# Attention and two MLPs on one core: values, extra transposes and transposes of probabilities in one TensorE block

### What is the reference?

```python
def _attn_ref(q, k, v, n_global, n_local):          # B 2, H 8, S 768, D 64; 8 global keys, 96 local
    scores = scale * np.matmul(q, k.transpose(0, 1, 3, 2))
    is_global = pos[None, :] < int(n_global)
    is_local = (rel >= 0) & (rel < int(n_local))
    keep = is_global | is_local
    bias = -slopes[:, None, None] * dist[None, :, :]
    scores = np.where(keep, scores + bias, -1000000000.0)
    a = np.exp(scores - np.max(scores, axis=-1, keepdims=True))
    a = a / (np.sum(a, axis=-1, keepdims=True) + 1e-09)
    return np.matmul(a, v)

def _moe_ref(x, g_ln, w_ch1, w_ch2):                # 1536 rows, 512 -> 2048 -> 512
    xn = (x - mu) / np.sqrt(var + 1e-06) * g_ln
    return x + np.maximum(xn @ w_ch1, 0.0) @ w_ch2

def _moe2_ref(x, w_tok1, w_tok2, w_ch1, w_ch2):     # token mix 768 -> 256 -> 768, then 512 -> 1536 -> 512
    h = np.maximum(xt @ w_tok1, 0.0) @ w_tok2
    u = x + h.transpose(0, 2, 1)
    return u + np.maximum(u @ w_ch1, 0.0) @ w_ch2
```

### What does the change do?

In rounds 1 and later TensorE does the values of step g - 1, the extra transpose of g - 1 and the probabilities of g in one block behind `hidden1(r)` (in round 1, ahead of it). The extra transposes of these rounds are written to S_BANK instead of T_BANK, so they wait until the scores of g have been read, and the next scores wait until they have been read. Tile k(n+1) is turned at the first step of a tile instead of the third, and q(n+2) at the fourth instead of q(n+1) at the first. ScalarE and VectorE do the ReLU of the round before the copies of the extra transpose.

```diff
@@ -151,7 +151,7 @@
 
         def e_bank(g):
 
-            return (3, H_BANK)[alone_extras.index(g) % 2] if g < ALONE else T_BANK
+            return (3, H_BANK)[alone_extras.index(g) % 2] if g < ALONE else S_BANK
 
         def slot_of(u):
 
@@ -176,7 +176,7 @@
             n, j = g // PAIRS, g % PAIRS
             if g >= ALONE:
 
-                kind, n = (("q", n + 1), ("x", n - 1), ("k", n + 1), ("", 0))[j]
+                kind, n = (("k", n + 1), ("x", n - 1), ("", 0), ("q", n + 2))[j]
             elif 1 <= g < PAIRS:
                 kind, n = {1: ("q", 1), 3: ("q", 2)}.get(g, ("", 0))
             elif g == ALONE - 1:
@@ -572,6 +572,9 @@
                 if last >= 0:
 
                     pe.wait_ge(biased, last + 1)
+                if g > ALONE + 1:
+
+                    wait_extra(g - 2)
                 first = n % T == 0
                 w = P if first else W
                 for a in range(2):
@@ -583,9 +586,7 @@
             def turn_probs(g):
 
                 pe.wait_ge(probs_ready, g + 1)
-                if g > ALONE:
-                    wait_extra(g - 1)
-                elif g >= 2:
+                if g >= 2:
 
                     pe.wait_ge(probsT_ready, g - 1)
                 m = 1 if (g // PAIRS) % T == 0 else 2
@@ -711,27 +712,28 @@
                     turn_probs(g)
                     scores(g + 1)
                     hidden1(r)
-                    values(g)
                     continue
+                if 1 < r < ROUNDS:
+                    hidden1(r)
+                if g - 1 < STEPS:
+                    values(g - 1)
+                if g - 1 < STEPS + PAIRS:
+                    if g > STEPS:
+                        wait_extra(g - 2)
+                    elif extra_of(g - 1)[0]:
+
+                        pe.wait_ge(biased, g + 1)
+                    extra(g - 1)
+                if g < STEPS:
+                    turn_probs(g)
                 if r == 1:
-
-                    turn_probs(g)
-                if r < ROUNDS:
                     hidden1(r)
-                if r > 1 and g < STEPS:
-                    turn_probs(g)
                 if r >= 1:
                     outward1(r - 1, range(CT // 2))
                 if g + 1 < STEPS:
                     scores(g + 1)
                 if r >= 1:
                     outward1(r - 1, range(CT // 2, CT))
-                if g < STEPS:
-                    values(g)
-                if g < STEPS + PAIRS:
-                    if g >= STEPS:
-                        wait_extra(g - 1)
-                    extra(g)
 
             def turn_xc(L, n0, j):
 
@@ -966,14 +968,16 @@
                     split_hi(next(units))
             for r in range(ROUNDS):
                 g = ALONE + r
-                extra(g - 1)
-                if g % PAIRS == 0 and g < STEPS:
-                    patch_v(g // PAIRS - 1)
                 if r == 0:
 
+                    extra(g - 1)
                     copy_turned(g)
                     exponents(g + 1)
                 relu_hi(r)
+                if g % PAIRS == 0 and g < STEPS:
+                    patch_v(g // PAIRS - 1)
+                if r:
+                    extra(g - 1)
                 if 0 < r < STEPS - ALONE:
                     copy_turned(g)
                 for _ in range(splits_in(r)):
@@ -1290,16 +1294,19 @@
                     extra(e)
             for r in range(ROUNDS):
                 g = ALONE + r
-                extra(g - 1)
+                if r == 0:
+
+                    extra(g - 1)
+                    add_bias(g + 1)
+                relu_lo(r)
+                if r:
+                    extra(g - 1)
                 if g % PAIRS == 0 and g <= STEPS:
                     finish_tile(g // PAIRS - 1)
-                    center_tile(g // PAIRS - 1)
-                if r == 0:
-
-                    add_bias(g + 1)
-                relu_lo(r)
                 if 0 < r < STEPS - ALONE - 1:
                     add_bias(g + 1)
+                if g % PAIRS == 0 and g <= STEPS:
+                    center_tile(g // PAIRS - 1)
                 if r % NF1 == 3:
                     scale_of(r // NF1)
                 if r and r % NF1 == 0:
```

### What does the profiler show before the change?

The page is one execution under the profiler, slowest core; times in us unless marked ns, Lnnn a source line. Parts: engine busy times, 40 slices in busy tenths (PEclk is TensorE's granted clock), DMA queues, the critical chain, the costliest instruction groups (busy, mean ns, idle before and its releaser), DMA issues.

```text
span 639.4 us, 8566 instructions
## 1 busy us (share of the span) xinstructions
PE 618.9 (97%) x3168; PEld 522.7 (82%) x3168; DVE 227.3 (36%) x528; ACT 246.4 (39%) x551; POOL 183.8 (29%) x181
## 2 busy tenths in 40 slices
PE   2999999999999999999999999999999999999997
PEld 2889788888888888888888888788888888888886
DVE  6388635343435343423231111863122212221112
ACT  2789565545454645443454444511011111111110
POOL 4234234353434343333777766500000000000000
PEclk9999999999999999999999999999999999999999
DMA  6443443332333232223455445100000100010001
GB/s 132 100 116 88 107 120 99 84 99 83 99 83 101 81 104 66 73 72 84 128 142 146 144 144 143 60 0 1 1 0 1 66 0 0 0 66 1 1 0 66
DMA packets 81589, 46.38 MB, mean 73 GB/s; under 512 B 39952, under 2 KB 72208, under 8 KB 81552
## 3 DMA queue, kind: packets, MB, share of 16 engines
q1 hardware_dynamic: 81552, 45.89, 26.1%
HBM read 42.73 MB, written 3.15 MB: 72 GB/s over the span
## 4 chain that ended last, share of the span: by engine, by line
PE 90%; DVE 4%; ACT 2%; issue 2%; DMA 1%; POOL 1%; DVEq 0%; SPq 0%; ACTq 0%
PE ps L524 27%; PE ps L526 26%; PE ps L525 26%; PE ps L616 4%; PE ps L594 3%; ACT probs L879 1%; PE ps L743 1%; PE ps L534 1%; PE ps L546 1%; PE ps L540 1%; POOL w_lo_a L475 1%; DVE probs L1163 1%; DMA limits<-in_n_local 1%; DMA stage<-in_moe_w_ch 0%; DVE qT_lo L1173 0%
## 5 line engine op out<-in xcount | busy, mean ns | idle before, releaser
L475 POOL TENSOR_TENSOR w_lo_a<-stage,w_hi_a 128x512 fp32r<-128x512 f32 x94 | 121.9, 1317 | 199.7 <-ACT w_hi_a L845 199.7
L524 PE MATMUL ps<-xT_hi,w_hi_a 128*128 128x512 f32 (+1 forms) x240 | 96.5, 402 | 0.9 <-DVE xT_lo L1227 0.5
L524 PE MATMUL ps<-w_hi_a,hT_hi 128*128 128x512 f32 x232 | 94.0, 405 | 0.0
L526 PE MATMUL ps<-xT_hi,w_lo_a 128*128 128x512 f32 (+1 forms) x240 | 93.8, 391 | 0.0
L525 PE MATMUL ps<-xT_lo,w_hi_a 128*128 128x512 f32 (+1 forms) x240 | 93.4, 389 | 0.0
L526 PE MATMUL ps<-w_hi_a,hT_lo 128*128 128x512 f32 x232 | 90.8, 392 | 0.0
L525 PE MATMUL ps<-w_lo_a,hT_hi 128*128 128x512 f32 x232 | 90.6, 390 | 0.0
L999 ACT ACTIVATE hT_hi<-ps 128x512 fp32r<-128x512 f32 x36 | 21.5, 598 | 170.2 <-PE ps L526 170.2
L1324 DVE SCALAR_TENSOR_TENSOR hT_lo<-ps,hT_hi 128x512 fp32r<-128x512 f32 x36 | 24.9, 692 | 149.4 <-ACT hT_hi L999 149.4
L1242 DVE SCALAR_TENSOR_TENSOR hT_lo<-ps,hT_hi 128x512 fp32r<-128x512 f32 x48 | 33.2, 691 | 120.7 <-ACT hT_hi L915 120.7
L915 ACT ACTIVATE hT_hi<-ps 128x512 fp32r<-128x512 f32 x48 | 28.7, 598 | 113.5 <-PE ps L526 113.5
(11 more groups left out here) (111 smaller groups left out, 975.0 us busy)
## 6 DMA issues: line engine op xcount, KB each, us to landing
stage<-in_moe_w_ch SPq DMA_DIRECT2D x120, 256.0 KB, 2.9
q_raw<-in_q SPq DMA_DIRECT2D x12, 256.0 KB, 3.2
k_raw<-in_k SPq DMA_DIRECT2D x12, 256.0 KB, 3.3
vt<-in_v SPq DMA_DIRECT2D x12, 256.0 KB, 3.2
out<-x SPq DMA_DIRECT2D x12, 256.0 KB, 2.1
stage<-in_moe_w_tok SPq DMA_DIRECT2D x6, 256.0 KB, 2.8
gain<-in_moe_g_ln SPq DMA_DIRECT2D x1, 256.0 KB, 4.4
limits<-in_n_global SPq DMA_DIRECT2D x1, 1.0 KB, 2.5
```

The costliest lines, as they stand in the source:

```text
L475: nc.gpsimd.tensor_tensor(w_lo(u), stage[:, u % 3, :], w_hi(u).bitcast(F32), ALU.subtract).then_inc(split, 1)
L524: pe.matmul(dst, a_hi, b_hi, start=first, stop=False)
L526: return pe.matmul(dst, a_lo, b_hi, start=False, stop=last)
```

### How fast was the old version?

| | before |
|---|---|
| median of 3 executions | 641.28 us (640.84 to 642.43) |
| span of the profiled execution | 639.4 us |
| PE (TensorE matmul) busy | 618.9 us, 97% |
| PEld (weight load) busy | 522.7 us, 82% |
| DVE (VectorE) busy | 227.3 us, 36% |
| ACT (ScalarE) busy | 246.4 us, 39% |
| POOL (GpSimd) busy | 183.8 us, 29% |
| PE busy from 90 to 300 us | 209.8 of 210 us |
| granted TensorE clock | full in every slice |

### What happened to the run time?

Change in run time: +1.2%.

| | before | after |
|---|---|---|
| median | 641.48 us | 649.11 us (648.69 to 649.90) |
| ratio, 95% interval | | 1.012 (1.0107 to 1.0133) |
| span of the profiled execution | 639.4 us | 646.9 us |

What follows compares the result with a forecast made beforehand. TensorE was taken to bound the overlapped rounds. The terms -2.2 - 1.2 + 7.3 gave +3.9 us; taking a little less, the forecast was 644.8 us, range 639.5 to 648.5 us.

Steps and rivals of the forecast that it cites:

- saved change between fp32 and fp32r products: Overlapped rounds: one fp32 block fewer between fp32r products saves about 0.08 us, in 28 rounds 2.2 us.
- late probabilities: Behind a q transpose, probabilities wait for VectorE to empty the bank; six waits of 0.2 us, 1.2 us saved.
- five stalls on q copies: In five q rounds scores, due at 3.02 us, wait for copies until 4.5 us: 1.45 us each, +7.3 us.
- the sixth, in round 1, has the up-projection between: Round 1: the up-projection lies between q transpose and scores, so this q round was left out of the stalls.
- The v patch: In q rounds ScalarE patches v before its q copies, from 0.83 + 0.28 for 0.62 us, to 1.73.
- K and x tiles: Rounds with k or x transposes: shorter chains of copies, ready near 3 us, so a cost of 0.
- ready near 3 us: K and x copies would finish near 3 us from the block's start, by the counting that put scores at 3.02.
- stall that might be absorbed: Some stall may be absorbed, so a little less than the sum of +3.9 us was taken.
- The way to the other side: A seam between fp32r and fp32 of 0.3 us would give 8.4 us in 28 rounds, about 639.0 us; faster 0.20.

Runs made afterwards that it cites:

- both edits: Changed kernel with q copies first in round 1 and scores last in the rounds with a q transpose: 640.88 us, ratio to before 0.9995.

### Why the prediction had the right direction and too small a size

The prediction was 644.8 us, +3.5 us, from three terms: -2.2 us for a saved change between fp32 and fp32r products, -1.2 us for late probabilities, +7.3 us for five stalls on q copies. Measured were +7.6 us, and 649.1 us lies above the range of 639.5 to 648.5 us.

**The main cause.** TensorE is the limit in the overlapped rounds, and the change makes it stand still there: in six rounds a q tile is turned into the bank of the scores. In five of them that is about 2.3 us of products ahead of the next scores, while emptying the bank takes ScalarE and VectorE 3.3 us and more; in the sixth, round 1, the copies began late. In these six rounds TensorE waited 8.0 us by the profile (9.5 us counted from start to start, with the loss on the first scores). The kernel became 7.6 us slower; small gains elsewhere make up the difference. With 1.4 us more of products put between (scores moved behind the second half of the down-projection in those six rounds) the kernel fell from 649.1 to 640.7 us: that one edit gives back all of the loss. The sharing of the bank by itself is not the cause: given to the kernel before, with the transposes left at the end of the round, it made it 1.1 us faster (ratio 0.9981, 0.9968 to 0.9994). This goes with the Trainium skill, PSUM — Partial Sum Buffer, "PSUM bank collisions raise a hardware error", which asks for semaphores by bank (and quadrant of partitions) and not by address; here the kernel's own semaphores show as the wait of scores on `qT_lo`, and no run tried an overlap.

**The step that failed: "the sixth, in round 1, has the up-projection between", priced at 0.** The prediction let the up-projection's 2.8 us cover the copies, so that this round would not stall. It is the dearest of the six, 2.6 us. The order on TensorE was read rightly, the order on ScalarE was not followed: in round 1 the q transpose stands ahead of the up-projection, but ScalarE's program now has the ReLU of that round ahead of the q copies, and this ReLU needs the end of the up-projection. So ScalarE sat idle for 2.88 us beside a full bank, and the copies began 4.9 us behind the transpose (76.41 to 81.29 us). With the copies put first in round 1 alone the kernel took 646.5 us, 2.6 us less, which is what this wait had been worth. The time came out 4.3 us above the forecast, and this term is most of it; the rest is in the terms below, each off by under 1 us and not all in one direction.

**The five later stalls, 1.45 us each: right mechanism, a little too dear.** The forecast added the v patch, ScalarE's copies and VectorE's copies to 4.5 us and set them against 3.0 us of TensorE's work. The stalls were 1.43, 1.30, 1.22, 1.21 and 1.21 us, 6.4 us in place of 7.3. The scores started 4.32 us behind the start of the block where I had 4.5, and were due at 3.12 us instead of 3.02, because the q transposes take 0.08 us more in the block than alone. The v patch, which I had put ahead of the copies as a cost, hides behind the transposes but for 0.1 us (0.2 us in one of the five), estimated from the 0.65 us between transposes and copies in the kernel before. The first scores behind each stall lose 0.08 us again, 0.5 us in all, which I had not counted.

**K and x tiles, priced at 0: nearly right.** One round with a k tile, in an attention tile with half the keys, stalled by 0.5 us: values take 0.39 us and probabilities 0.14 us there in place of 0.83 and 0.36, so the lead on which "ready near 3 us" rested was 0.7 us shorter, and I had priced all tiles by a full one. I also took 0.4 us off the sum for stall that might be absorbed; none was. About 0.3 us came from the part before the overlap and do not belong to the change: there both kernels do the same work, and TensorE reached its full pace a little later in the profiled execution of the changed kernel (the lines are in the last section).

**One change between fp32 and fp32r products saved in each of 28 rounds, -2.2 us: right sign, a third too large.** A round with no extra transpose went from 7.60 to 7.51 us, one with an extra transpose from 7.98 to 7.93 us. What is saved at the up-projection (2.84 to 2.72 us) is partly lost inside the block, where the four transposes of a tile take 0.44 us to the start of the next four in place of 0.36. That is about 1.6 us in 28 rounds. The way to the other side that I named, a seam worth 0.3 us, did not occur.

**The late probabilities, -1.2 us: right.** Behind a q transpose the kernel before wrote the probabilities late, because they shared its bank. The up-projection with this wait took 3.05 us in the six rounds behind a q transpose and 2.84 in others, 1.3 us in all; the bank alone, which takes this wait away, gave 1.1 us.

With both stalls repaired what remains of the change is not to be told from the kernel before by its median (ratio 0.9995, 0.9983 to 1.0008); in its executions at a granted clock of 0.999 or more it took about 639.5 us, and in its profiled execution the overlapped rounds were 2.0 us shorter than before. Whether that shows in the median stays open.

### What carries over to other kernels?

When a transpose is moved to another bank, write down for each bank both distances on the limiting engine: from the write to the next use of the bank, and the chain of all readers between (here 2.3 us of products against 3.3 us of copies). Follow that chain through the programs of the reading engines, in every special round, the first of a pipeline above all: an operation that stands ahead of the copies and waits for later work of the limiting engine costs its whole wait, as the ReLU in round 1 did. A transpose whose result is needed a tile later belongs where the most work lies between it and the next use of its bank, not where it makes a neat block.

### What did the runs show of the hardware?

- Where fp32r products follow fp32 transposes, the first of them costs about 0.08 us more on TensorE (0.31 us to the next start in place of 0.23), and as much appears between two groups of transposes from different tiles (0.44 in place of 0.36 us from q to probabilities), where I had expected nothing. The cause was sought for neither: that the format is the reason is the prediction's reading, and no run changed it alone.
- The granted clock can fall for a few microseconds to the lower of its two levels and cost 2 us. In the profiled execution with the bank alone it was 0.67 from 34 to 38 us and 0.50, that is 1.2 GHz, from 38 to 42 us, where that of the run with both edits stays at 1.00 for the whole of 20 to 60 us. Ahead of it TensorE had waited 1.40 us for ScalarE's exponentials, as it had in the kernel before, where no fall followed. Windows of the run with the bank alone (us; busy time and count of PE, PEld, DVE, ACT, POOL; clock, DMA share, GB/s):

```profile
30.00:34.00 4.00, 3.80 (x30) 3.24 (x29) 1.79 (x8) 3.94 (x10) 0.83 (x3) 1.00 0.94 249
34.00:38.00 4.00, 2.68 (x13) 2.69 (x14) 3.49 (x10) 2.79 (x11) 1.01 (x1) 0.67 0.00 0
38.00:42.00 4.00, 4.00 (x22) 4.00 (x20) 1.73 (x7) 1.49 (x5) 2.66 (x5) 0.50 0.46 130
42.00:46.00 4.00, 4.00 (x36) 3.92 (x36) 2.96 (x8) 3.96 (x13) 0.00 (x0) 0.98 0.08 18
```

The overlapped rounds of that execution began at 74.61 us in place of 72.44, and the rest ran at full clock. In the run with the copies first in round 1 a like fall to 0.50, from 26 to 30 us, behind four microseconds in which TensorE was busy for 1.98 by its records (3.61 in the changed kernel), cost nothing: its rounds began at 72.78 us, those of the changed kernel at 72.77. TensorE had been faster ahead of it, from 20.87 us on, and spent what it won in a wait of 2.02 us on a q copy in place of 0.39; behind it, from 24.75 us on, the products of both executions start 0.21 us apart, though the changed kernel's row reads 1.00. The mean clocks of the executions with both edits (five at 0.994, five at 0.999 to 1.000) suggest that falls come in some executions of a kernel and not in others, so a difference of 2 us needs several executions of each.
- A granted clock of 1.00 does not by itself mean full pace. Early in the kernel before, 128x256 products start 0.21 us apart (29.16 to 29.37 below), and a little later 0.12 us apart (31.08 to 31.20), with 1.00 in the rows of both stretches (26 to 30 and 30 to 34 us). When the pace doubles differs by execution, and that is the 0.3 us before the overlap. Timelines of PE from 28.8 to 32.3 us, of the kernel before and then of the kernel after, at the same work:

```profile
29.16 0.41 PE L525 MATMUL ps<-kT_lo,qT_hi 128*128 128x256 f32 x1
29.37 0.41 PE L526 MATMUL ps<-kT_hi,qT_lo 128*128 128x256 f32 x1
29.58 0.70 PE L594 MATMUL ps<-ident,probs 128*128 128x128 f32 x4
30.12 0.56 PE L616 MATMUL ps<-vt,probsT 128*128 128x64 f32 x4
```

```profile
29.57 1.06 PE L595 MATMUL ps<-ident,probs 128*128 128x128 f32 x4
30.42 0.92 PE L617 MATMUL ps<-vt,probsT 128*128 128x64 f32 x4
```

Four transposes took 0.54 us to the next start before and 0.85 after, and the wait of 1.40 us on the exponentials that follows in both ended at 35.79 and at 36.14 us.
